# Convolution lengths 128 x 90 become 90 x 128, and one GpSimd instruction makes both sums of a complex product

**Trace summary.** How to read it: one execution, slowest core, us unless ns; L and a number is a source line. 1 busy time by engine, 2 the same in 40 slices (tenths; PEclk the granted TensorE clock), 3 DMA queues, 4 the chain that set the end, 5 groups by cost and what they waited for, 6 DMA issues and landing times.

```text
span 2210.0 us, 37642 instructions
## 1 busy us (share of the span) xinstructions
PE 2051.5 (93%) x11012; PEld 1688.2 (76%) x11012; DVE 1646.6 (75%) x3538; ACT 971.2 (44%) x1655; POOL 1318.1 (60%) x1554
## 2 busy tenths in 40 slices
PE   7999999999999894699999999988399999999996
PEld 5888888888888653588888888877378888888896
DVE  3888888888888659677777777766577777777785
ACT  2111111111111060376676667666266566566674
POOL 1999999999999630436666667554313333333342
PEclk8999999999999995699999999999799999999998
DMA  3111111111111144111111111112701111111110
GB/s 105 46 50 50 50 50 50 50 50 51 51 51 51 61 192 135 36 27 42 42 42 42 43 42 41 36 33 29 211 20 43 45 47 44 45 48 42 35 42 18
DMA packets 96260, 120.85 MB, mean 55 GB/s; under 512 B 14942, under 2 KB 83682, under 8 KB 95362
## 3 DMA queue, kind: packets, MB, share of 16 engines
q1 hardware_dynamic: 75330, 81.72, 12.6%
q0 software_dynamic: 18624, 36.51, 6.1%
q10 hardware_dynamic: 2176, 1.07, 0.2%
HBM read 82.42 MB, written 38.71 MB: 55 GB/s over the span
## 4 chain that ended last, share of the span: by engine, by line
PE 50%; DVE 2%; ACT 2%; issue 2%; SPq 1%; DMA 0%; POOL 0%; ACTq 0%; DVEq 0%; POOLq 0%
PE bank L1204 8%; PE bank L1206 8%; PE bank L1205 8%; PE bank L1539 7%; PE bank L1541 7%; PE bank L1540 7%; PE bank L1242 2%; PE bank L1199 1%; SPq L1156 1%; PE bank L1534 1%; PE bank L1576 1%; DVE w2s L1679 1%; ACT ht L1615 1%; ACT w2s L1604 1%; DVE w2s L1363 0%
## 5 line engine op out<-in xcount | busy, mean ns | idle before, releaser
L1522 POOL DMA_INDIRECT out<-orow,xg_b x194 | 194.9, 1005 | 423.5 <-DVE orow L1688 371.9
L1357 DVE SCALAR_TENSOR_TENSOR ht<-bank,ht 128x512 fp32r<-128x512 f32 x388 | 266.9, 689 | 171.5 <-ACT ht L1294 166.1
L1667 DVE SCALAR_TENSOR_TENSOR ht<-bank,ht 128x512 fp32r<-128x512 f32 x388 | 259.1, 685 | 150.1 <-ACT ht L1615 143.9
L1615 ACT ACTIVATE ht<-bank 128x512 fp32r<-128x512 f32 x388 | 229.0, 599 | 216.0 <-PE bank L1541 216.0
L1177 POOL DMA_INDIRECT regions<-srow,place_a x194 | 193.0, 995 | 205.4 <-DVE place_a L1448 160.3
L1294 ACT ACTIVATE ht<-bank 128x512 fp32r<-128x512 f32 x388 | 230.9, 596 | 185.1 <-PE bank L1206 181.7
L1167 POOL DMA_INDIRECT xg_a<-token_rows,pick x194 | 220.6, 1137 | 148.9 <-issue 148.6
L344 ACT ACTIVATE uparts<-us 128x540 fp32r<-128x540 f32 x64 | 41.9, 654 | 589.1 <-PE bank L373 482.5
L436 DVE TENSOR_TENSOR tmp<-bank,consts 90x512 f32<-90x512 f32 (+1 forms) x320 | 197.6, 618 | 50.0 <-POOL yb L520 37.0
L519 POOL TENSOR_TENSOR side<-tmp 90x256 f32<-90x256 f32 (+1 forms) x320 | 212.6, 665 | 17.6 <-DVE tmp L438 13.0
L520 POOL TENSOR_TENSOR side<-tmp 90x256 f32<-90x256 f32 (+1 forms) x320 | 212.5, 664 | 0.0
(11 more groups left out here) (235 smaller groups left out, 5394.8 us busy)
## 6 DMA issues: line engine op xcount, KB each, us to landing
us<-xc SPq DMA_DIRECT2D x64, 180.0 KB, 2.5
vs<-vc SPq DMA_DIRECT2D x64, 180.0 KB, 2.3
xe<-xc SPq DMA_DIRECT2D x64, 180.0 KB, 2.3
xg_b<-regions SPq DMA_DIRECT2D x41, 260.0 KB, 2.8
token_rows<-big SPq DMA_DIRECT2D x3, 2580.0 KB, 8.2
w_parts<-w1a SPq DMA_DIRECT2D x8, 512.0 KB, 6.9
w_whole<-w2a SPq DMA_DIRECT2D x8, 512.0 KB, 7.9
w_next<-w1b SPq DMA_DIRECT2D x8, 512.0 KB, 10.2
```

The lines of the kernel that those rows point to most:

```text
L1357: V.scalar_tensor_tensor(ht[:, 1, cols], bank[:, g % 4, :], 0.0, ht[:, 0, cols].bitcast(F32), ALU.max, ALU.subtract).then_inc(hid_lo, 1)
L1615: nc.scalar.activation(ht[:, 0, 512 * g:512 * g + 512], bank[:, g % 4, :], ACT.Relu).then_inc(hid_hi, 1)
L1667: V.scalar_tensor_tensor(ht[:, 1, cols], bank[:, g % 4, :], 0.0, ht[:, 0, cols].bitcast(F32), ALU.max, ALU.subtract).then_inc(hid_lo, 1)
```

**Old kernel.**

| what | value |
|---|---|
| median of 3 runs | 2213.64 us |
| profiled execution | 2211.84 us, span 2210.0 us |
| TensorE busy | 2051.5 us (93%) |
| VectorE busy | 1646.6 us (75%) |
| GpSimd busy | 1318.1 us (60%) |
| ScalarE busy | 971.2 us (44%) |
| mean granted TensorE clock | 0.964 |
| the convolution's loop | from about 45 to 760 us, one pair about 11 us |

**Reference program.**

```python
B, S, D = x.shape                                   # 2, 11456, 128, float32
h_filt = (np.maximum(pos_emb @ w1, 0.0) @ w2) * np.exp(-0.01 * pos)[:, None]
u = x * v
L = 2 * S
Uf = np.fft.rfft(u, n=L, axis=1)
Hf = np.fft.rfft(h_filt, n=L, axis=0)
y = np.fft.irfft(Uf * Hf[None], n=L, axis=1)[:, :S, :]
attn = x * y
# then _moe_ref(attn), then _moe2_ref: softmax gate, argmax expert, relu(x @ w1[e]) @ w2[e]
```

**Change tried.** N1 and N2 trade places. A stage-1 product now has 90 rows to sum over, 128 output rows and 180 columns in place of 128, 90 and 256; stage 2 has 180 columns in place of 256, stage 3 256 in place of 180, and stage 4 becomes eight products of 90 columns (the data are now the weights) in place of two of 360. The sine tables get a second half of opposite sign, so that GpSimd makes both sums with one addition whose second operand is read with its halves in reverse order; ScalarE writes a negated copy of the filter's imaginary part for this. The filter stage has 16 steps of 90 x 8 taps in place of 15 of 128 x 6. The taps go to DRAM in four transfers after it and are read back pair by pair, in place of ScalarE's copy out of SBUF. The arithmetic that turns a found row into an index in the routing is rearranged for the new order.

```diff
-N1, N2 = 128, 90
+N1, N2 = 90, 128
-QA = B * N2
+QA = B * N1
-GRP = 3
+GRP = 4
...
-        "tw_c": np.cos(t1), "tw_s": np.sin(t1),
+        "tw_c": np.cos(t1), "tw_s": np.concatenate([-np.sin(t1), np.sin(t1)], 1),
...
+                sp.wait_ge(tap_kept, steps)
+                some = PAIRS // len(taps_out)
+                for k, done in enumerate(taps_out):
+                    sp.dma_start(tap_rows[:, k * some:(k + 1) * some],
+                                 big[0:N1, k * some * 2 * N2:(k + 1) * some * 2 * N2].rearrange(
+                                     "p (i c n) -> p i c n", c=2, n=N2)).then_inc(done, 16)
...
                     for j in range(GRP):
-                        mm = pe.matmul(bank[:, 2 + 2 * r + j // 2, j % 2 * 256:j % 2 * 256 + 256],
-                                       hid[:, r, j * P:(j + 1) * P], hw2_s[:, :], start=True, stop=True)
+                        mm = pe.matmul(bank[0:N1, 2 + 2 * r + j // 2, j % 2 * 256:j % 2 * 256 + 256],
+                                       hid[:, r, j * N1:(j + 1) * N1], hw2_s[:, :], start=True, stop=True)
...
                     sp.dma_start(us[:, r, 0:4], xc[:, bass.ds(i, 1)].squeeze(1)).then_inc(x_in[r], 16)
+                    sp.dma_start(us[:, r, 4:6], tap_rows[:, bass.ds(i, 1)].squeeze(1)).then_inc(t_in[r], 16)
...
+                sp.wait_ge(taps_out[0], 16)
                 for i in range(6):
                     load_uv(i, i % 2)
...
-                def stage_taps(i, r):
-                    wait(act, u_split, i - 1)
-                    nc.scalar.activation(us[:, r, 4:6, :],
-                                         taps[:, :, bass.ds(2 * i, 2)].rearrange("p n d -> p d n"),
-                                         ACT.Copy).then_inc(staged, 1)
-                    act.wait_ge(staged, i + 1)
+                def split_u(i, half, r):
+                    act.wait_ge(t_in[r], 16 * half + 16)
...
-                        nc.scalar.activation(hs[:, 1 - r].rearrange("p a c k -> p (a c k)"),
-                                             bank[0:N2, 2, :], ACT.Copy).then_inc(spectrum, 1)
+                        nc.scalar.activation(hs[:, 1 - r, 0:2].rearrange("p a c k -> p (a c k)"),
+                                             bank[:, 2, 0:2 * HALF], ACT.Copy)
+                        nc.scalar.activation(hs[:, 1 - r, 2].rearrange("p c k -> p (c k)"),
+                                             bank[:, 2, HALF:2 * HALF], ACT.Copy, scale=-1.0).then_inc(spectrum, 1)
...
-                        o = bank[0:N2, b, :].rearrange("p (a t k) -> p a t k", a=2, t=2)[:, :, t, :]
+                        o = bank[:, b, 0:2 * HALF].rearrange("p (a t k) -> p a t k", a=2, t=2)[:, :, t, :]
                         pe.matmul(o, u[0], f[0], start=True, stop=False)
                         pe.matmul(o, u[0], f[1], start=False, stop=False)
                         mm = pe.matmul(o, u[1], f[0], start=False, stop=True)
...
-                    o = bank[:, 7, 0:4 * N2]
-                    pe.matmul(o, const("f4_c"), wb[:, r, 0].rearrange("p s n -> p (s n)"),
-                              start=True, stop=False)
-                    pe.matmul(o, const("f4_ns"), wb[:, r, 1].rearrange("p s n -> p (s n)"),
-                              start=False, stop=True).then_inc(s4_done, 1)
+                    for c in range(4):
+                        o = bank[:, 7, c * N1:(c + 1) * N1]
+                        pe.matmul(o, wb[:, r, 0, c, :], const("f4_c"), start=True, stop=False)
+                        mm = pe.matmul(o, wb[:, r, 1, c, :], const("f4_ns"), start=False, stop=True)
+                    mm.then_inc(s4_done, 1)
...
+                    if peeled and i == 2:
+                        for done in taps_out:
+                            dve.wait_ge(done, 16)
...
-                def sums(src, dst, half_w, minus_first):
-                    (a, b), h = src, half_w
-                    re_op, im_op = (ALU.subtract, ALU.add) if minus_first else (ALU.add, ALU.subtract)
-                    nc.gpsimd.tensor_tensor(dst[0], a[:, 0:h], b[:, h:2 * h], re_op)
-                    return nc.gpsimd.tensor_tensor(dst[1], a[:, h:2 * h], b[:, 0:h], im_op)
+                def crossed(s, rows, width, dst):
+                    a, b = (tmp[0:rows, s, k, 0:width].rearrange("p (a n) -> p a n", a=2) for k in range(2))
+                    return nc.gpsimd.tensor_tensor(dst, a, b[:, ::-1, :], ALU.add)
```

More of the change, by code:

```diff
@@ L67, in dft_tables @@
         "g3_im": np.concatenate([-np.sin(f2), np.cos(f2)], 1),
-        "tw3_c": np.cos(t1).T, "tw3_s": np.sin(t1).T,
+        "tw3_c": np.cos(t1).T, "tw3_s": np.concatenate([np.sin(t1).T, -np.sin(t1).T], 1),
         "f4_c": np.cos(f1).T / N, "f4_ns": -np.sin(f1).T / N,
@@ L74, in dft_tables @@
     t["win"] = np.where(s < S, win, np.float32(0))
-    t["inval"] = np.stack([np.where(s < S, 0, 100)] * B, 1).reshape(N1, QA)
+    t["inval"] = np.concatenate([np.where(s < S, 0, 100).T] * B, 1)
     t["padding"] = np.concatenate([np.full((P, 1), np.array(int(NOWHERE), np.int32).view(np.float32)),
@@ L99, in invert_tables @@
     number = np.tile(np.repeat(np.arange(Q), SIDE), (P, 1))
-    mark = (1 + np.arange(N1)[:, None] / N1) * 2.0 ** (np.arange(QA)[None] - QA // 2)
+    mark = (1 + np.arange(P)[:, None] / P) * 2.0 ** (np.arange(QA)[None] - QA // 2)
     return {"number": number, "mark": mark}
@@ L135, in wait, with build @@
     eng.wait_ge(sem, n)
-def build(nc, xc, vc, post, hw1, hw2, gates, w1a, w2a, w1b, w2b, ctab, btab, itab, out, places, bplaces):
+def build(nc, xc, vc, xn, post, hw1, hw2, gates, w1a, w2a, w1b, w2b, ctab, btab, itab, out, places, bplaces):
     ctx = ExitStack()
@@ L147, in build @@
         token_rows = nc.dram_tensor("token_rows", (1 + B * N, ROW), F32, kind="Internal").ap()
+        tap_rows = nc.dram_tensor("tap_rows", (N1, PAIRS, 2, N2), F32, kind="Internal").ap()
         regions = nc.dram_tensor("regions", (NULL + 256, W), F32, kind="Internal").ap()
@@ L167, in build @@
         middle = Space(nc, low + 2 * weight_bytes)
-        big = middle.take("big", [P, B * N2 * ROW])
+        big = middle.take("big", [P, QA * ROW])
         behind_big, behind_weights = middle.at, low + 3 * weight_bytes
@@ L184, in build @@
         next_weights = tuple(next_space.take(f"{k}_next", [P, E * FF]) for k in ("w1", "w2"))
-        taps = side[:, 0:N2 * D].rearrange("p (n d) -> p n d", d=D)
+        taps = big[0:N1, 0:N2 * D].rearrange("p (d n) -> p n d", n=N2)
+        positions = big[:, N2 * D:N2 * D + N // 2]
         prod = big[:, :].rearrange("p (b n d) -> p b n d", b=B, d=ROW)
@@ L194, in build @@
         hid_done, hid_kept, tap_done, tap_kept = sem("hid_done"), sem("hid_kept"), sem("tap_done"), sem("tap_kept")
-        GN = GRP * P
+        GN = GRP * N1
         steps = N2 // (2 * GRP)
@@ L199, in build @@
         hw1_s, hw2_s = sb("hw1_s", [P, P], stack=filt), sb("hw2_s", [P, 2 * D], stack=filt)
-        LOADS = 5
+        LOADS = 4
+        taps_out = [sem(f"taps_out{k}") for k in range(4)]
         positions_in = [sem(f"positions_in{k}") for k in range(LOADS)]
@@ L209, in _ @@
                 for k in range(LOADS):
-                    sp.dma_start(big[:, k * part:(k + 1) * part], post[:, k * part:(k + 1) * part]).then_inc(
+                    sp.dma_start(positions[:, k * part:(k + 1) * part], post[:, k * part:(k + 1) * part]).then_inc(
                         positions_in[k], 16)
@@ L224, in hidden @@
                     wait(pe, hid_kept, g - 1)
-                    pe.matmul(bank[:, r, 0:GN], hw1_s[:, :], big[:, g * GN:(g + 1) * GN],
+                    pe.matmul(bank[:, r, 0:GN], hw1_s[:, :], positions[:, g * GN:(g + 1) * GN],
                               start=True, stop=True).then_inc(hid_done, 1)
@@ L258, in keep @@
                     w = const("win")[:, at].rearrange("p (h j) -> p h j", h=2).unsqueeze(3).broadcast_to(
-                        [P, 2, GRP, D])
-                    got = bank[:, 2 + 2 * r:4 + 2 * r, :].rearrange("p b n -> p (b n)")[:, 0:2 * GRP * D]
+                        [N1, 2, GRP, D])
+                    got = bank[0:N1, 2 + 2 * r:4 + 2 * r, :].rearrange("p b n -> p (b n)")[:, 0:2 * GRP * D]
                     nc.vector.tensor_tensor(taps[:, at, :].rearrange("p (h j) d -> p h j d", h=2),
@@ L270, in build @@
         gated = sem("gated")
-        staged = sem("staged")
+        t_in = [sem("t_in0"), sem("t_in1")]
         u_hi, u_split = sem("u_hi"), sem("u_split")
@@ L278, in build @@
         prod_kept = sem("prod_kept")
[L280 to L285, removed]
-        tmp = sb("tmp", [P, 3, 2, 512], stack=conv)
[L287 to L292, removed]
+        conv = Space(nc, low)
+        us = sb("us", [N1, 2, 6, N2], stack=conv)
+        vs = sb("vs", [N1, 4, N2], stack=conv)
+        xe = sb("xe", [P, 4, N1], stack=conv)
+        uparts = sb("uparts", [N1, 2, 2, 6, N2], F32R, stack=conv)
+        f1_parts = sb("f1_parts", [N1, 2, 2 * N1], F32R, stack=conv)
```

(110 more changed lines are left out.)

**Forecast.** TensorE was taken to bound the convolution's loop: its turn falls from 10.98 to 10.2 us, about 50 us over 64 pairs, less 20 us at the start, leaving about 30 us of gain: 2183 us, between 2155 and 2250.

**After the run.** Run time went up by 3.3%.

The changed kernel takes 2285.32 us (median of 4 runs, 2284.1 to 2289.76) against 2213.46 us beside it. The ratio is 1.0328, with a 95% interval of 1.031 to 1.0346: it is slower by 72 us. The profiled execution took 2289.76 us, with a span of 2288.0 us, 78 us over the span before; it is the slowest of the four, 4.4 us over their median.

What follows compares the result with a forecast made beforehand.

Steps and rivals of the forecast that it cites:

- In the convolution's loop TensorE sets the pace: Convolution's loop: TensorE, busy throughout at full clock, sets the turn of 10.98 us; GpSimd has 10.75 and VectorE 9.40.
- TensorE's sum: TensorE's work in one turn of the convolution's loop after the change: 10.2 us together, 0.8 us less a turn.
- Stage 2 and 3: Convolution's loop on TensorE: 24 stage-2 records at 0.153 us, 3.7 us; stage 3 8 x 0.43, 3.5 us.
- Stage 1: Convolution's loop on TensorE: 18 products fall from 2.1 to about 1.6 us a turn if time goes with columns.
- stage 4: Convolution's loop on TensorE: keeps its columns but in 16 short records, estimated at 1.4 us against about 1.2 before.
- The start: Ahead of the convolution's loop: longer filter product and waiting for taps written to DRAM, 20 us in all.
- The filter's longer product: Filter stage: its second product grows from 90 records to 128, at 0.215 us about 8 us.
- The transfers: Taps to DRAM, 5.9 MB in four transfers: a quarter takes 5 us, all 19; first loads may queue behind them.
- The rival: Stage 1 at 180 columns falls to float32 rate, 0.30 us a product: turn about 14 us, near 2430 us; slower overall 0.40.
- a relief on GpSimd is worth no more than what TensorE gives: Convolution's loop: GpSimd is nearly full too, 10.75 us of 10.98, but relieving it gains only what TensorE gives.

**Why the prediction was wrong.**

It forecast 2183 us, 30 us faster; measured were 2285 us, 72 us slower. The main cause of the loss is a ring of waits in the turn of the convolution's loop. VectorE's product with `x` waits for the end of stage 4, and behind it in VectorE's order stand the two third rotations and the next pair's first rotation, for which TensorE's third stage-1 block waits. With that one product moved behind the third rotations the kernel took 2233.1 us, 52.2 us less than the changed kernel, and the turn fell from 11.66 to 10.93 us. The second cause is the taps' way through DRAM: with the taps' transfers left out, and input loaded in their place, the kernel took 2262.4 us, 22.9 us less. If the two add up, which no run shows, they are 75 us and cover the 72. They do not explain the missing gain: without the ring the kernel is still 50 us over the forecast, since TensorE's own work hardly shrank.

- **"In the convolution's loop TensorE sets the pace", with the turn as the sum of TensorE's work. This is the step that failed.** It was read from a busy time of 10.98 us in a turn of 10.98, and it was carried over to a kernel with another balance. The swap took work from blocks that VectorE's chain runs beside (the first two blocks of stage 1 and 2) and gave it to those inside the ring: from the start of the third stage-1 block to the start of the next turn it is 5.90 us before and 7.16 us after, with 1.0 us more in stage 3, 0.8 more in stage 4 and 0.5 less in stage 2. On VectorE's side the third rotations grew from 0.44 to 0.60 us an instruction, from start to start. Together the ring came to 11.66 us, while TensorE had work for 10.93. That VectorE's busy time fell, from 9.40 to 8.77 us a turn, did not matter: what counted was which of its work lay behind stage 4.
- **The kernel before had no slack at this place either,** which its busy time hides:

```profile
405.15 0.53 DVE L436 TENSOR_TENSOR tmp<-bank,consts 128x360 f32<-128x360 f32 x1 [0.57 <-POOL yb L520]
406.64 0.68 DVE L438 TENSOR_TENSOR tmp<-bank,consts 90x512 f32<-90x512 f32 x1
407.37 0.35 PE L371 MATMUL bank<-f_parts,uparts 128*90 128x256 f32 x1
```

The first rotation ends at 407.32 us and the third stage-1 block starts at 407.37. Over fifty turns this block starts 0.39 us after the record ahead of it, the second block 0.23. There it was VectorE's wait for GpSimd's sum of `yb`, not the end of stage 4, that held it: with GpSimd's joined sum alone in that kernel the distance fell to 0.24 us.

- **TensorE's sum itself was put at 10.2 us and is 10.93** (the turn without the ring; 10.98 before): the forecast was too low by 0.73 us a turn, or 47 us over 64 pairs. Stage 2 and 3 came out as forecast (3.7 and 3.5 us). Stage 1 was put at 1.6 us "if its time goes with its columns" and took 18 times 0.111 us, 2.0 us; stage 4 was put at 1.4 us and its 16 records, 0.111 us apart, take 1.7. Both now have weights of 128 columns in 4-byte elements. With stage 1's weights cut to 90 columns (which leaves part of the transform out) and its 180 moving columns kept, on top of the moved product, the distance fell to 0.087 us and the kernel by 26.4 us, to 2206.7 us. So in stage 1 the mechanism of the forecast, fewer columns for less time, was undone by the weight loads: 128 columns of them last longer, 0.111 us, than 180 moving columns, 0.087. For stage 4 this is argued, not shown: its weights have 128 columns too and its distance is the same, while half of a 180-column float32 record's 0.153 us, an estimate for 90 columns, would be 0.077. The Trainium skill, page "TensorE: Matmul & The Clock Gate", section "LDWEIGHTS (loading the stationary operand)", says that a load takes about its columns divided by 1.2 in nanoseconds, whatever the rows; worked out from that, as an estimate, it is 107 ns for 128 columns and 75 ns for 90. The trace agrees: the products start 0.111 us apart with 128 columns of weights, and with 90 they start 0.087 us apart, more than the load's 75 ns.
- **The start was put at 20 us and cost 33.3.** The filter's longer product was right in kind (8 us forecast, the stage ends 10 us later). The transfers were mis-sized: 12 us were allowed for them, and they cost 23, since the first load waits 9 us for the first quarter and its `v`, issued behind the other three, takes 14 us to land.
- **The rival, a fall-back of float32r to the float32 rate at 180 columns, did not happen.** At 0.30 us a product stage 1 would have shown it at once; the distance was 0.111 us, and 0.087 us with weights of 90 columns.
- **That a relief on GpSimd is worth no more than what TensorE gives was right but for a little.** The joined sum alone, in the kernel before, brought GpSimd from 10.75 to 9.43 us a turn, and the kernel to 2207.0 us, 5.8 us less (0.3%); some 3 us of them lie in the loop, where the third stage-1 block no longer comes late.

**What to carry to other kernels.**

When an engine is full, its sum of work is only a lower bound for the loop: before adding up, follow the ring through the other engines' instruction order and ask which blocks the change makes longer inside it and which outside. A block that starts right when another engine's instruction ends, as the third stage-1 block did before the change, has no slack there, however full its engine looks. An instruction that waits for the last stage of a skewed turn should stand behind all work that does not need that stage; here one block moved was worth 52 us. Count a short matrix product by the longer of its moving columns and its weights' load, as stage 1 here (0.111 us by its weights, 0.087 by its columns), and count a detour through DRAM with the queue that the next loads stand in.

**What the runs showed of the hardware.**

GpSimd's joined addition of 128x360 took 0.95 us as a rule, but 1.66 us where it ran beside VectorE's split of `uparts`, which reads two operands from SBUF (the timelines of GpSimd and of VectorE in the changed kernel):

```profile
414.94 0.95 POOL L537 TENSOR_TENSOR yb<-tmp 128x360 f32<-128x360 f32 x1 [0.97 <-DVE tmp L449]
415.86 1.66 POOL L537 TENSOR_TENSOR zb<-tmp 128x360 f32<-128x360 f32 x1
```

```profile
415.57 1.14 DVE L459 TENSOR_TENSOR uparts<-us,uparts 90x768 fp32r<-90x768 f32 x1
```

The split itself took 0.95 us at the start (at 76.85 us), where GpSimd stood still. The Trainium skill, page "SBUF — State Buffer", section "Who interferes with whom", says that a VectorE instruction with two SBUF inputs contends with a GpSimd instruction that reads SBUF. The trace agrees: 0.7 us more on the one side and 0.2 on the other.
